# First expert product of a routed feed-forward block with the weights as the stationary operand

## The edit

`up` now takes a 128x128 block of weights as the stationary operand and the 128 tokens of `XT` as the moving one. Where it had 24 matmuls of 512 columns a tile, it has 96 of 128 columns, each with its own weight load at an address taken from a register. The output has the hidden index on the partitions, so VectorE writes the parts straight into `HT`, in two halves of 512 columns, and the crossbar transposes of h and the TensorE transposes of the last tile are left out. `pA` and `pB` take the tiles in turn; up(t) waits for the split of tile t-2 instead of t-1. The transposes of x stay. `down` computes as before and waits for the split alone.

```diff
-        pH, pHT, pY, pX = pA, pB, pO, pP
+        pH, pY, pX = (pA, pB), pO, pP
+        HW2 = F // 2
@@ sync
             def turn_x(t):
                 sp.wait_ge(s_xin[t], 16)
-                wait(sp, s_h, t - 1)
+                wait(sp, s_h, 2 * (t - 1))
                 sp.dma_start_transpose(XT[:, t % 2, :, :].rearrange("p a (d n) -> p (a d) n", n=P),
                                        XIN16[:, t, :]).then_inc(s_xt[t % 2], 16)
-            def turn_h(t):
-                for a, s in ((0, s_hhi), (1, s_hlo)):
-                    sp.wait_ge(s, t + 1)
-                    wait(sp, s_y, t - 1)
-                    sp.dma_start_transpose(HT[:, t % 2, a, :].rearrange("p (f n) -> p f n", n=P),
-                                           HN[:, a, :]).then_inc(s_ht[a][t % 2], 16)
-            turn_x(1)
-            for t in range(NT - 1):
-                turn_h(t)
-                if t + 2 < NT:
-                    turn_x(t + 2)
+            for t in range(1, NT):
+                turn_x(t)
@@ tensor
+            def up_block(off, t, f, d, which, start, stop):
+                at = off + (d // (DC // 2) * 4 * CHUNK + d % (DC // 2) * F + f * P)
+                o = pH[t % 2][:, f * P:(f + 1) * P]
+                cols = slice(d * P, (d + 1) * P)
+                for m, (low, a) in enumerate(which):
+                    last = pe.matmul(o, W[:, bass.ds(at + CHUNK if low else at, P)], XT[:, t % 2, a, cols],
+                                     start=start and m == 0, stop=stop and m == len(which) - 1, skip_group_check=True)
+                return last
             def up(t):
                 ...
-                wait(pe, s_hlo, t)
-                for n in range(F // 512):
+                wait(pe, s_hlo, 2 * (t - 1))
+                for f in range(FC):
                     for d in range(DC):
-                        at = off + (d // (DC // 2) * 4 * CHUNK + d % (DC // 2) * F + n * 512)
-                        last = product(pH[:, n * 512:(n + 1) * 512], XT[:, t % 2, 0, :], XT[:, t % 2, 1, :], d, at, DC)
-                last.then_inc(s_h, 1)
+                        last = up_block(off, t, f, d, ((1, 0), (0, 0), (0, 1)), f % (FC // 2) == d == 0, d == DC - 1)
+                    if f % (FC // 2) == FC // 2 - 1:
+                        last.then_inc(s_h, 1)
-            def last_ht():
-                ...
-            def down(t, halves=(0, 1)):
+            def down(t):
                 off = tab(0, t, 0, PARTS * (RING - 1))
+                pe.wait_ge(s_hlo, 2 * t + 2)
                 if t < NT - 1:
-                    for a in range(2):
-                        pe.wait_ge(s_ht[a][t % 2], turned(t))
                     wait(pe, s_yc, t)
...
             up(NT - 1)
-            down(NT - 2, halves=(0,))
-            last_ht()
-            down(NT - 2, halves=(1,))
+            down(NT - 2)
             down(NT - 1)
@@ vector
             def split_h(t):
-                ...
+                for half in range(2):
+                    k = 2 * t + half + 1
+                    cols = slice(half * HW2, (half + 1) * HW2)
+                    h, hi, lo = pH[t % 2][:, cols], HT[:, t % 2, 0, cols], HT[:, t % 2, 1, cols]
+                    dve.wait_ge(s_h, k)
+                    if half == 0:
+                        wait(dve, s_y, t - 1)
+                    dve.tensor_scalar(hi, h, 0.0, HSC / (XS * WS), ALU.max, ALU.mult).then_inc(s_hhi, 1)
+                    dve.tensor_scalar(h, h, 0.0, HSC / (XS * WS), ALU.max, ALU.mult).then_inc(s_hr, 1)
+                    dve.wait_ge(s_hr, k)
+                    dve.tensor_tensor(lo, h, hi, ALU.subtract).then_inc(s_hlo, 1)
```

More of the change, by code:

```diff
@@ L908, in lsh_attention_moe_kernel @@
         HT = low_at.take(2, 2, F, dt=f16)
-        HS = HT[:, (NT - 1) % 2, :, :].rearrange("p a n -> p (a n)").bitcast(fp32)
         def rt(shape, dt):
@@ L946, in lsh_attention_moe_kernel @@
         xn = XN[:, :, :].rearrange("p c n -> p (c n)")
-        HN = xn[:, 0:F].bitcast(f16).rearrange("p (a n) -> p a n", a=2)
         ROWH = xn[:, NC * P:NC * P + NC * P // 2].bitcast(f16).rearrange("p (c n) -> p c n", c=NC)
@@ L1175, in lsh_attention_moe_kernel @@
         s_hlo = sem("s_hlo")
[L1176 to L1179, removed]
         s_y = sem("s_y")
@@ L1294, in first_up @@
                 pe.wait_ge(s_ready, tab(1, 0, 8, 8 * E))
[L1295 to L1304, removed]
-            def last_ht():
-                pe.wait_ge(s_hs, 1)
-                for f in range(FC):
-                    last = pe.transpose(pHT[:, f * P:(f + 1) * P], HS[:, f * P:(f + 1) * P], idf[:, :])
-                last.then_inc(s_hp, 1)
-            def down(t, halves=(0, 1)):
+                pe.wait_ge(s_xhi, 1)
+                for f in range(FC):
+                    for d in range(DC):
+                        up_block(off, 0, f, d, ((1, 0), (0, 0)), f % (FC // 2) == d == 0, False)
+                pe.wait_ge(s_xlo, 1)
+                for f in range(FC):
+                    for d in range(DC):
+                        last = up_block(off, 0, f, d, ((0, 1),), False, d == DC - 1)
+                    if f % (FC // 2) == FC // 2 - 1:
+                        last.then_inc(s_h, 1)
+            def down(t):
                 off = tab(0, t, 0, PARTS * (RING - 1))
+                pe.wait_ge(s_hlo, 2 * t + 2)
                 if t < NT - 1:
-                    for a in range(2):
-                        pe.wait_ge(s_ht[a][t % 2], turned(t))
                     wait(pe, s_yc, t)
-                else:
-                    pe.wait_ge(s_hc, 1)
-                for f in range(halves[0] * FC // 2, (halves[-1] + 1) * FC // 2):
+                for f in range(FC):
                     at = off + ((f // (FC // 2) * 4 + 2) * CHUNK + f % (FC // 2) * DM)
                     last = product(y_of(t)[:, 0:DM], HT[:, t % 2, 0, :], HT[:, t % 2, 1, :], f, at, FC)
-                if halves[-1] == 1:
-                    last.then_inc(s_y, 1)
+                last.then_inc(s_y, 1)
             first_xt()
@@ L1421, in _ @@
                 yc(t)
-            last_relu()
-            last_hc()
+            split_h(NT - 1)
             yc(NT - 2)
```

## The program it belongs to

```python
# attention with a hash mask; its output is x, (2, 768, 512)
attn = softmax(where(q_bucket == k_bucket, q @ k.T / 8, -1e9));  x = attn @ v
# each of the 1536 tokens goes to one of 8 experts; w1: (8, 512, 1024), w2: (8, 1024, 512)
for b, s:
    e = argmax(x[b, s] @ w_gate)   if s == 0 or gate(x[b, s]) < 0.5   else the expert of token s - 1
    p = softmax(x[b, s] @ w_gate)
    h = maximum(x[b, s] @ w1[e], 0)
    out[b, s] = p[e] * (h @ w2[e])
```

## The kernel as it stood

| | |
|---|---|
| median of 3 runs | 525.44 us (524.36 to 528.83) |
| profiled execution: time, span | 524.26 us, 522.2 us |
| PE busy, whole span | 471.1 us (90%) |
| 318 to 444 us: DMA queue q10 (ScalarE's; the weights) | 20.97 MB, 56.1% of the 16 engines' time |
| 318 to 444 us: DMA queue q1 (SyncE's; 20 transposes of h, 10 of x) | 7.72 MB, 47.7% of the 16 engines' time |
| 444.5 to 515 us: PE busy, DMA share | 70.24 of 70.50 us, 0.43 |
| mean ns of one instruction: L379 GpSimd, L365 and L371 ScalarE | 2129, 1047 and 1048 |

### Its profile

How to read it: one execution, slowest core, us unless ns; L and a number is a source line. 1 busy time by engine, 2 the same in 40 slices (tenths; PEclk the granted TensorE clock), 3 DMA queues, 4 the chain that set the end, 5 groups by cost and what they waited for, 6 DMA issues and landing times.

```text
span 522.2 us, 10957 instructions
## 1 busy us (share of the span) xinstructions
PE 471.1 (90%) x4232; PEld 272.1 (52%) x4232; DVE 274.7 (53%) x409; ACT 295.3 (57%) x271; POOL 329.8 (63%) x179
## 2 busy tenths in 40 slices
PE   6889998999999999999778798896799997999994
PEld 3457766666766666667753343342344443444441
DVE  5776677776666766754767335153134433233531
ACT  3178777797878787778681620746575875300000
POOL 1248776969696978887234993498388789630001
PEclk9999999999999999999958899899699999899998
DMA  7665664544558422200194768999999999484320
GB/s 192 150 167 121 153 160 130 146 87 145 145 153 234 127 68 62 50 3 3 40 357 123 137 152 172 309 211 191 210 314 232 343 262 237 101 177 101 75 32 0
DMA packets 112002, 79.25 MB, mean 152 GB/s; under 512 B 87555, under 2 KB 96143, under 8 KB 111954
## 3 DMA queue, kind: packets, MB, share of 16 engines
q1 hardware_dynamic: 94462, 37.41, 36.0%
q10 hardware_dynamic: 14452, 33.02, 21.3%
q0 software_dynamic: 3040, 8.13, 5.0%
HBM read 47.99 MB, written 8.13 MB: 107 GB/s over the span
## 4 chain that ended last, share of the span: by engine, by line
PE 40%; DMA 15%; DVE 13%; ACT 12%; POOL 10%; issue 8%; ACTq 0%; SPq 0%; DVEq 0%; POOLq 0%
DMA W<-in_moe_w 12%; POOL W L379 8%; PE pA L1277 6%; PE pO L1277 6%; ACT room L365 4%; ACT room L717 4%; PE pB L601 3%; PE pB L602 3%; DMA room<-in_k 3%; PE pA L584 3%; PE pA L585 3%; ACT W L371 2%; DVE room L811 2%; PE pO L640 2%; PE pO L644 2%
## 5 line engine op out<-in xcount | busy, mean ns | idle before, releaser
L511 POOL TENSOR_TENSOR room<-room 128x1536 f16<-128x1536 f32 x46 | 142.7, 3104 | 56.9 <-ACT room L723 56.8
L379 POOL TENSOR_TENSOR W<-room,W 128x1024 f16<-128x1024 f32 x64 | 135.1, 2129 | 42.5 <-ACT W L371 41.4
L365 ACT ACTIVATE room<-W 128x1024 f32<-128x1024 f32 x64 | 65.2, 1047 | 80.8 <-DMA W<-in_moe_w 61.7
L1277 PE MATMUL pO<-W,room 128*128 x432 | 98.7, 386 | 12.0 <-issue 12.0
L1277 PE MATMUL pA<-W,room 128*128 x432 | 101.0, 393 | 9.2 <-DVE XN L1386 3.6
L811 DVE TENSOR_REDUCE room<-pA 128x2 f32<-128x1536 f32 x46 | 80.6, 1752 | 47.1 <-PE pA L585 47.1
L717 ACT ACTIVATE room<-pB 128x1536 f32<-128x1536 f32 x48 | 69.5, 1448 | 46.7 <-PE pB L602 46.4
L1277 PEld LDWEIGHTS pA<-W,room 128*128 128x128 f16 x432 | 43.4, 101 | 64.3 <-issue 17.9
L1277 PEld LDWEIGHTS pO<-W,room 128*128 128x128 f16 x432 | 42.7, 99 | 65.3 <-issue 16.9
L1381 DVE TENSOR_SCALAR XN<-pA 128x1024 f16<-128x1024 f32 x18 | 22.0, 1225 | 95.6 <-PE pA L1277 88.2
L723 ACT ACTIVATE room<-room 128x1536 f16<-128x1536 f32 x48 | 71.2, 1483 | 1.5
(11 more groups left out here) (209 smaller groups left out, 592.8 us busy)
## 6 DMA issues: line engine op xcount, KB each, us to landing
W<-in_moe_w ACTq DMA_DIRECT2D x28, 1024.0 KB, 6.5
room<-room SPq DMA_DIRECT2D x93, 96.0 KB, 2.2
W<-in_moe_w SPq DMA_DIRECT2D x4, 1024.0 KB, 10.0
room<-in_q SPq DMA_DIRECT2D x16, 192.0 KB, 3.4
W<-in_v ACTq DMA_DIRECT2D x4, 768.0 KB, 5.8
x_rows<-XN SPq DMA_DIRECT2D x12, 256.0 KB, 3.2
room<-in_k SPq DMA_DIRECT2D x15, 192.0 KB, 3.8
room<-XN SPq DMA_TRANSPOSE x36
```

The lines of the kernel that those rows point to most:

```text
L365: act.activation(FULL[:, place(r), half * HW:(half + 1) * HW], raw(r)[:, half * HW:(half + 1) * HW], ACT.Copy, scale=WS).then_inc(s_full, 1)
L379: pool.tensor_tensor(parts(r)[:, 1, cols], FULL[:, place(r), cols], parts(r)[:, 0, cols], ALU.subtract).then_inc(s_ready, 1)
L511: pool.tensor_tensor(PTL[:, n % NP, :, :], E32[:, n % 2, :, :], PTH[:, n % NP, :, :], ALU.subtract).then_inc(s_lo, 1)
L1277: last = pe.matmul(o, l[:, cols], r, start=k == m == 0, stop=k == n - 1 and m == 2)
```

## On the chip

The edit cost 4.6% of the run time.

The kernel takes 548.46 us (median of 10 runs) against 527.02 us for the kernel before in the same series: a ratio of 1.0455, 95% interval 1.0401 to 1.0509, so it is slower by 4 to 5%.

The account below looks back on a forecast made before the run. The prediction took TensorE's own work on 38 expert products from 285 us as the bound: 16 us of waits removed, less 5 us of dearer matmuls, plus a little freed DMA, counted as 14 us, gave 511 us, range 502 to 536 us.

Parts of the forecast that it names:

- The price of the matmuls: In `up`, 96 matmuls of 128 columns with fresh weight loads should take about 5.5 us, 0.3 us more a tile.
- strongest way to the other side: In `up`, register addresses need 80 ns per matmul: 7.7 us a tile, about 555 us; slower by over 1%: chance 0.23.
- The gains: On TensorE, removed waits less dearer matmuls, plus a little from freed DMA, counted as 14 us.
- waits for transposed h: In front of `down`, TensorE's waits for the transposes, 12.0 us, would be removed.
- 16 us of waits: On TensorE, waits of `down` for transposes, 12.0 us, and first wait of `up` for the split, 3.6 us, removed.
- 5 us of dearer matmuls: In `up`, a fresh weight load per short matmul costs 0.3 us more a tile, some 5 us over all.
- a little from the DMA: On the DMA engines, two thirds fewer transposes let weight loads land sooner; a little gain, no separate size given.
- the last expert's weights ready 15 to 20 us sooner: On the weight-load chain, fewer crossbar transposes should make the last expert ready about 15 to 20 us earlier.

## Afterwards

### Why the prediction was wrong

The forecast was 511 us, faster; the kernel takes 548.46 us, 4.5% slower than before. The main cause is the work of TensorE's sequencer: the new first product needs 64 register operations a tile for the addresses of its weight blocks, where the old one needed 16, and each that the short matmuls cannot cover costs about 117 ns. `up` grew from 5.18 to 7.05 us. With fixed addresses and the same 96 loads and matmuls it took 5.36 us, and the kernel 504.52 us, ratio 0.968 to the kernel before.

The price of the matmuls, forecast as 0.3 us more a tile from attention's short matmuls, was right for the matmuls: with fixed addresses `up` grew by 0.18 us, to 5.36 us. The failed step was to take that as the price of `up`. In attention the addresses are constants; here they come from registers, and the term measured 1.87 us a tile. The forecast named this as its strongest way to the other side, with 80 ns a matmul, 7.7 us an `up` and 555 us, which is near what came; but the 80 ns were an assumption and charged to all 96 matmuls, where the runs charge 64 operations, and everything slower by over 1% got a chance of 0.23. The evidence was in the trace before: the view of the line lists the register operations, 11 of them in 1.2 us, and 64 at that cadence are 7.7 us, more than the 5.4 us of matmuls they must hide behind. (`up` took 7.05 us because 12 of the 64 run ahead under the `down` in front of it.)

A second term was not in the sum at all: the read of a tile's place from a table, 0.47 us of sequencer work in front of `down`. It was hidden while the sequencer ran ahead of 512-column matmuls. Once `up` left it no lead, TensorE stood still for 0.6 us a tile, 10.8 us in all. With the table read once a tile for both products these pauses fell to 0.6 us in all, and the kernel took 540.17 us.

The two terms add up, to within a tenth. Against the kernel with fixed addresses, `up` is 1.69 us longer, the pause 0.60 us, `down` 0.17 us: 18 tiles make 44 us, and the measured difference is 43.9 us by the medians, about 40 us by the ratios to the kernel before.

The gains were judged rightly in mechanism, and in size nearly, in part by luck. The waits for transposed h (12.0 us) and for the split (3.6 us) went. With fixed addresses, where the sequencer costs nothing, the kernel was 521.27 - 504.52 = 16.8 us faster than before; the forecast had 14 us, from 16 us of waits, 5 us of dearer matmuls and a little from the DMA. In the traces all waits of TensorE fell from 22.0 to 3.3 us, and the dearer matmuls cost 18 times 0.18 = 3.2 us. The sum had no term for TensorE's clock: in the kernel before, the four products right behind waits of 2.2 to 7.9 us took 6.6 to 7.5 us instead of 5.18, 7.2 us more together, in stretches where the granted clock was 0.83 to 0.94 of the full 2.4 GHz. Right behind the longest wait matmuls stood 0.43 us apart, the pace of the 1.2 GHz level, instead of 0.216 us. So these waits cost more than their length.

The forecast also had the last expert's weights ready 15 to 20 us sooner. That held where TensorE kept its pace: with fixed addresses the last low part started at 425 us instead of 450 us, with 48 register operations a tile at 435 us. In the profile of the changed kernel it started at 457 us, although the crossbar's share of the DMA engines had fallen from 47.7% to 17.2%. New weights may be loaded only when TensorE is through with an expert. The first load of the last expert was issued at 420.9 us before, at 431.6 us in the changed kernel and at 400.3 us with fixed addresses: a freed resource is worth nothing to a stage that waits for another.

The dose of register operations confirms the cause. With 48 a tile (in every second block all three matmuls use one address), `up` took 5.36 us and the kernel 518.08 us, 0.997 of the kernel before; with 64, 7.05 us and 548.46 us, 1.046 of it; with 96 (an address for each matmul), 10.78 us and 619.73 us, 1.185 of it. From 64 to 96 each adds 117 ns; followed back, that line meets the 5.36 us of the matmuls at about 50 a tile, an estimate, and with 48 they are indeed hidden.

The recorded duration of such an operation, 46 ns, led one expectation astray: 16 operations fewer a tile were to save 0.74 us and saved 1.69 us, down to the floor of the matmuls. The Trainium skill, page "Perfetto Trace Analysis", section "Sequencer-only Instruction (DRAIN, etc)", says that the profiler reports only the execution of such an instruction, and neither its fetch and decode nor the push behind it. The trace agrees: 46 ns recorded, 0.12 us from start to start.

### What to carry to other kernels

When long matmuls are cut into short ones, count the sequencer's work beside the columns: register operations per matmul and table reads per tile, priced from start to start where the sequencer runs free (here 0.12 us an operation, and 0.6 us of standstill for a table read), against the time of the matmuls that must cover them. The 24 long matmuls of the old `up` hid its 16 operations completely (5.18 us, back to back); the same split cost `up` 3.5% with constant addresses and 36% with addresses from registers. If the split is wanted for what it saves elsewhere (here 17 us), first cut the addresses to be computed, by reusing one register for several matmuls or by reading a table once. Reading the table once was tried in full (540.17 us); a kernel that computes everything with 48 operations a tile was not tried.

### What the runs showed of the hardware

A register operation on TensorE's sequencer is recorded with 46 ns, but takes 117 ns of the path when nothing covers it (an `up` with 64 and with 96 of them: 7.05 and 10.78 us). Whether the rest is its fetch, or the weight load behind it waiting for the register, was not tried.

Weight loads of 128x128 were no limit at 128 columns: 96 pairs of load and matmul took 5.36 us, 55.8 ns a pair, at the 2.4 GHz level of the clock (granted clock 1.00 from 444.5 to 495 us with fixed addresses). The Trainium skill, page "TensorE: Matmul & The Clock Gate", section "Back-to-back issue gap", gives about 81 ns a matmul for a stream of such pairs at 128 columns; the run with fixed addresses does not show it, and the measurement decides. (In the changed kernel the matmuls in the middle of an `up` do stand 81 ns apart, but there the register operations set the pace.) The same page of the Trainium skill, section "Wait — 56ns, not 53.3ns?", gives 55.6 ns for matmuls back to back, and that agrees.
